# Scores of the first 1024 keys by 64-row products on the two halves of the TensorE array

## What was changed

In the first 1024 columns of a tile's scores, each 128-row product becomes products of 64 rows: the upper 64 rows of the array compute one bank of 512 keys, the lower 64 rows the other bank. Each half sums three terms (high x high, rest x high, high x rest); the term rest x rest is left out there. The last 128 columns stay as they were, with four terms. To bring the keys into place, the split on GpSimd (on VectorE for the first two pairs) writes the high parts of keys 0 to 511 and 512 to 1023 beside each other, and the rests beside each other, in three instructions in place of one for each part. In every second tile the order of the keys is rotated by 128, so the transposes read the probabilities from shifted places.

```diff
--- before.py
+++ after.py
@@ -127,6 +127,15 @@
     AV_LAST = {4: (0, 0), 7: (1, 0), 0: (2, 1), 2: (3, 1)}
     KEYS_A, KEYS_B = range(0, 5), range(5, NK)
     EARLY_KEYS = 1
+
+    LEFT, RIGHT = slice(0, D), slice(D, 2 * D)
+    K_PLACES = [(slice(0, 4), (slice(0, 4), LEFT), (slice(4, 8), LEFT)),
+                (slice(4, 8), (slice(0, 4), RIGHT), (slice(4, 8), RIGHT)),
+                (slice(8, 9), (slice(8, 9), LEFT), (slice(8, 9), RIGHT))]
+    HIGHS = len(K_PLACES) + 1
+    K_HIGH, K_LOW, K_BOTH = slice(0, 512), slice(512, 1024), slice(1024, S)
+    TOP, BOTTOM = "top", "bottom"
+    ROWS = {TOP: slice(0, D), BOTTOM: slice(D, P)}
     INV_AT = 512 - P
 
     def prep_round(s):
@@ -298,20 +307,22 @@
                 eng.wait_ge(kq_transposed, 9 * i - 9)
             if not (isinstance(i, int) and i < 1):
                 eng.wait_ge(kq_split, i)
-            raw = k_raw[par][:, :, :].rearrange("p h (j d) -> p (h j) d", d=D)
-            hl = k_hl[par][:, :, :, :].rearrange("p h j n -> p (h j) n")
+            raw4 = k_raw[par][:, :, :].rearrange("p h (j d) -> p h j d", d=D)
 
             ops.tensor_tensor(q_sum[:, :, :], q_raw[par][:, :, 0:D], q_raw[par][:, :, D:2 * D], ALU.add).then_inc(q_summed, 1)
-            ops.tensor_copy(hl[:, :, 0:D], raw).then_inc(high_chain, 1)
+            for n, (chunks, high, low) in enumerate(K_PLACES):
+                ops.tensor_copy(k_hl[par][:, :, high[0], high[1]], raw4[:, :, chunks, :]).then_inc(high_chain, 1)
             eng.wait_ge(q_summed, 2 * i + 1)
             eng.nop(nofuse=True)
             ops.tensor_scalar(q_sum[:, :, :], q_sum[:, :, :], 0.5 * D ** -0.5, None, ALU.mult).then_inc(q_summed, 1)
-            eng.wait_ge(high_chain, 2 * i + 1)
-            ops.tensor_tensor(hl[:, :, D:2 * D], raw, hl[:, :, 0:D], ALU.subtract)
+            for n, (chunks, high, low) in enumerate(K_PLACES):
+                eng.wait_ge(high_chain, HIGHS * i + n + 1)
+                eng.nop(nofuse=True)
+                ops.tensor_tensor(k_hl[par][:, :, low[0], low[1]], raw4[:, :, chunks, :], k_hl[par][:, :, high[0], high[1]], ALU.subtract)
             eng.wait_ge(q_summed, 2 * i + 2)
             eng.nop(nofuse=True)
             ops.tensor_copy(q_hl[par][:, :, 0:D], q_sum[:, :, :]).then_inc(high_chain, 1)
-            eng.wait_ge(high_chain, 2 * i + 2)
+            eng.wait_ge(high_chain, HIGHS * i + HIGHS)
             ops.tensor_tensor(q_hl[par][:, :, D:2 * D], q_sum[:, :, :], q_hl[par][:, :, 0:D], ALU.subtract).then_inc(kq_split, 1)
 
         def split_v(eng, ops, i, par):
@@ -535,11 +546,27 @@
 
                 col, n = SC_PARTS[buf][part]
                 out = sc[:, SC_AT[buf] + col:SC_AT[buf] + col + n]
-                heads = [(s if s < MIX else s + 1, 0 if s < MIX else 1)] if s != MIX else [(MIX, 0), (MIX + 1, 1)]
-                terms = [(x, qc, h) for qc, h in heads for x in (qT[par], qTs[par])]
+                terms = [(x, qc, h) for qc, h in heads_of(s) for x in (qT[par], qTs[par])]
                 for m, (x, qc, h) in enumerate(terms):
-                    last = nc.tensor.matmul(out, x[:, qc * P:(qc + 1) * P], kT[par][:, h, col:col + n],
+                    last = nc.tensor.matmul(out, x[:, qc * P:(qc + 1) * P], kT[par][:, h, K_BOTH],
                                             start=m == 0, stop=m == len(terms) - 1)
+                return last
+
+            def heads_of(s):
+
+                return [(s if s < MIX else s + 1, 0 if s < MIX else 1)] if s != MIX else [(MIX, 0), (MIX + 1, 1)]
+
+            def both_halves(par, s, buf):
+
+                high = {TOP: qT[par], BOTTOM: qTs[par]}
+                low = {TOP: qTs[par], BOTTOM: qT[par]}
+                terms = [(x, qc, h, keys) for qc, h in heads_of(s) for x, keys in ((high, K_HIGH), (low, K_HIGH), (high, K_LOW))]
+                for m, (x, qc, h, keys) in enumerate(terms):
+                    for part, rows in enumerate((TOP, BOTTOM)):
+                        col, n = SC_PARTS[buf][part]
+                        out = sc[:, SC_AT[buf] + col:SC_AT[buf] + col + n]
+                        last = nc.tensor.matmul(out, x[rows][ROWS[rows], qc * P:(qc + 1) * P], kT[par][ROWS[rows], h, keys],
+                                                start=m == 0, stop=m == len(terms) - 1)
                 return last
 
             def main_scores(i, par, s):
@@ -549,8 +576,7 @@
                     pe.wait_ge(q_swapped, 32 * i + 32)
                 if not (isinstance(T, int) and T < 2):
                     pe.wait_ge(exp_done, T - 1)
-                scores(par, s, 0, (par + s) % 2)
-                scores(par, s, 1, (par + s) % 2).then_inc(own_scores, 1)
+                both_halves(par, s, (par + s) % 2).then_inc(own_scores, 1)
 
             def product(G, g, par, keys, T_last, inverse=None):
 
@@ -575,7 +601,8 @@
                     pe.wait_ge(rest_done, 3 * T + r - 1)
                 for n in range(P_ROUND[r]):
                     j = ROUND * r + n
-                    last = nc.tensor.transpose(bank(buf, r)[:, n * P:(n + 1) * P], prob[buf][:, j * P:(j + 1) * P], ident[:, :])
+                    at = (j + buf) % NK * P
+                    last = nc.tensor.transpose(bank(buf, r)[:, n * P:(n + 1) * P], prob[buf][:, at:at + P], ident[:, :])
                 last.then_inc(p_transposed, 1)
 
             def multiply(i, par, s, start, T, part):
```

## The computation

```python
def _attn_ref(q, k, v):            # 4 batches, 8 heads, 1152 keys, head_dim 64, float32
    q_pool = q.reshape(B, H, S // 2, 2, D).mean(axis=3)      # 576 queries per head
    scores = 1.0 / np.sqrt(D) * np.matmul(q_pool, k.transpose(0, 1, 3, 2))
    scores = scores - np.max(scores, axis=-1, keepdims=True)
    attn = np.exp(scores)
    attn = attn / (np.sum(attn, axis=-1, keepdims=True) + 1e-09)
    return np.matmul(attn, v)

def reference(...):
    x = attention output, as 2304 tokens x 512
    x = _moe_ref(x, w_in, w_out)   # dense ELU feed-forward, 512 -> 2048 -> 512
    return _moe2_ref(x, ...)       # 8 experts, each token to one, 512 -> 1024 -> 512
```

## Where the time went without the edit

| | before |
|---|---|
| median of 3 executions | 1367.4 us (1365.31 to 1369.56) |
| span of the profiled execution | 1364.4 us |
| TensorE busy | 1295.2 us (95%) |
| VectorE busy | 883.3 us (65%) |
| ScalarE busy | 712.7 us (52%) |
| GpSimd busy | 415.4 us (30%) |

### Its profile

One profiled execution on the slowest core, in us unless ns is written; L12 is line 12 of the kernel. 1 busy time (PEld: TensorE's weight loads), 2 busy tenths in 40 slices (PEclk: granted clock), 3 DMA queues, 4 the chain that ended last, 5 costly groups with the idle time before them and its releaser, 6 DMA issues. The chain is left out here.

```text
span 1364.4 us, 23781 instructions
## 1 busy us (share of the span) xinstructions
PE 1295.2 (95%) x7590; PEld 1139.6 (84%) x7591; DVE 883.3 (65%) x1733; ACT 712.7 (52%) x1391; POOL 415.4 (30%) x323
## 2 busy tenths in 40 slices
PE   5999999999999999899999999999839999999996
PEld 4888888888888888798989898989638888888885
DVE  6888888888888888764656565656476615533251
ACT  5888888888888887643222222222335425342241
POOL 3444444444444410022222222222243313222131
PEclk9999999999999999899999999999959999999998
DMA  6133332222232210453010101000156614423110
GB/s 198 52 90 90 89 89 89 89 89 89 89 89 89 89 55 19 162 166 108 1 47 0 46 0 46 0 24 1 41 192 253 198 70 154 161 69 135 41 32 27
DMA packets 65697, 114.76 MB, mean 84 GB/s; under 512 B 5392, under 2 KB 31136, under 8 KB 65650
## 3 DMA queue, kind: packets, MB, share of 16 engines
q1 hardware_dynamic: 61138, 101.84, 23.3%
q0 software_dynamic: 4512, 12.33, 2.9%
HBM read 89.41 MB, written 16.61 MB: 78 GB/s over the span
## 5 line engine op out<-in xcount | busy, mean ns | idle before, releaser
L446 DVE TENSOR_TENSOR pT_l<-tp,pT_h 128x512 fp32r<-128x512 f32 (+1 forms) x432 | 229.4, 553 | 57.5 <-ACT pT_h L360 52.5
L360 ACT ACTIVATE pT_h<-tp 128x512 fp32r<-128x512 f32 (+1 forms) x432 | 205.0, 495 | 89.1 <-PE tp L578 84.6
L578 PE MATMUL tp<-ident,prob 128*128 128x128 f32 x1296 | 208.2, 280 | 4.3 <-DVE pT_l L446 1.6
L790 ACT ACTIVATE ex<-hid 128x384 f32<-128x384 f32 x96 | 47.2, 492 | 281.1 <-PE hid L880 281.1
L757 POOL TENSOR_TENSOR g_l<-g_f,g_h 128x384 fp32r<-128x384 f32 x96 | 98.4, 1025 | 302.1 <-ACT g_h L770 302.1
L541 PE MATMUL sc<-kT,qT 128*128 128x512 f32 (+1 forms) x480 | 178.2, 373 | 11.2 <-ACT prob L398 10.1
L452 DVE TENSOR_REDUCE own_max<-sc 128x1 f32<-128x1024 f32 x144 | 175.0, 1215 | 11.0 <-PE sc L541 11.0
L398 ACT ACTIVATE prob<-sc,neg_max 128x1152 f32<-128x1152 f32 x144 | 176.1, 1223 | 3.7 <-DVE negated L487 3.7
L564 PE MATMUL out_ps<-pT_h,v_hl 128*128 128x256 f32 (+1 forms) x576 | 171.7, 314 | 1.2 <-DVE x_raw L462 1.1
L541 PE MATMUL sc<-kT,qTs 128*128 128x512 f32 (+1 forms) x480 | 170.0, 356 | 0.0
L564 PE MATMUL out_ps<-pT_l,v_hl 128*128 128x256 f32 (+1 forms) x576 | 161.5, 297 | 0.0
(11 more groups left out here) (202 smaller groups left out, 2735.2 us busy)
## 6 DMA issues: line engine op xcount, KB each, us to landing
we_raw<-in_moe_w_dram SPq DMA_DIRECT2D x64, 512.0 KB, 4.3
qTs<-qT SPq DMA_DIRECT2D x32, 320.0 KB, 4.0
stage_k<-in_k_dram SPq DMA_DIRECT2D x16, 576.0 KB, 4.1
stage_q<-in_q_dram SPq DMA_DIRECT2D x16, 576.0 KB, 5.7
v_raw<-in_v_dram SPq DMA_DIRECT2D x16, 576.0 KB, 6.7
inv_bc<-rs_dram SPq DMA_DIRECT2D x32, 144.0 KB, 3.0
xT_dram<-x_out SPq DMA_DIRECT2D x16, 288.0 KB, 2.2
x_f<-xT_dram SPq DMA_DIRECT2D x6, 768.0 KB, 5.0
```

The lines of the kernel that those rows point to most:

```text
L360: nc.scalar.activation(pT_h[:, j:j + n, at:at + P], bank(odd, r)[:, 0:n * P].rearrange("p (j n) -> p j n", n=P), ACT.Copy).then_inc(high_d ...
L446: nc.vector.tensor_tensor(pT_l[:, j:j + n, at:at + P], bank(odd, r)[:, 0:n * P].rearrange("p (j n) -> p j n", n=P), pT_h[:, j:j + n, at:at ...
L578: last = nc.tensor.transpose(bank(buf, r)[:, n * P:(n + 1) * P], prob[buf][:, j * P:(j + 1) * P], ident[:, :])
L790: nc.scalar.activation(ex[:, fc % RING, :], hid[fc % RING][:, 0:N], ACT.Exp).then_inc(ex_ready, 1)
```

## Forecast, written ahead of the run

The prediction took TensorE to set the pace in the attention stage, busy 352.99 of 360 us. Saved slots of 37 us, less 14 for the mode and 3 for waits, gave 20 us: 1347 us, range 1329 to 1374.

## Measured

Run time went up by 0.62%.

The changed kernel takes 1375.96 us (1375.23 to 1376.48), the one before 1368.11 us with its runs beside it: a ratio of 1.0062, 95% interval 1.0047 to 1.0076. It is slower by 8 us, where 20 us less was forecast.

What follows compares the result with a forecast made beforehand.

Steps and rivals of the forecast that it cites:

- the halves run side by side: First 1024 score columns, attention stage: two 64-row products share one slot, leaving 30 of 40 slots per pair of heads.
- The weight loads, six per tile: Score products on TensorE: six loads need about 0.66 us, beside three slots of 0.69 us.
- The slower outcome that was named: Score products: halves do not overlap, six in turn for four add 74 us, 1441 us; slower in all had chance 0.19.
- the work moved to GpSimd is free: Splitting of keys on GpSimd: it has room, being busy for 146.24 of 360 us.
- the price of the mode, 14 us: Score blocks on TensorE: leaving the new mode costs an estimated 0.1 us per tile, 14 us over 144 tiles.
- the loss to waits, 3 us: Attention stage: some tiles will wait for VectorE and ScalarE, idle only 51 and 65 us; an estimated 3 us.
- The full saving, 37 us: Attention-stage scores: ten slots of 0.23 us saved, 2.3 us per pair of heads, 37 us over 16 pairs.

## Looking back

### Why the prediction was wrong

**What happened, in one line.** Putting the array into the 64-row mode and back in each of the 144 tiles costs more than the saved slot brings, and the kernel is slower by 8 us. With the keys split in three pieces, the rotation and all four terms the kernel took 1366.39 us in 128-row products and 1406.34 us in 64-row products, so the mode costs 40 us there; without the fourth term the latter is the changed kernel, 1375.96 us, so the slot brings 30 us back. Taken in the other order the shares differ: the kernel before with the slot left out, in 128-row products, took 1355.77 us, which is 12 us faster, and the changed kernel is 20 us above that. The price of the mode and the worth of the slot depend on each other, 40 against 30 us or 20 against 12; in either order the mode costs more.

**Right: the halves run side by side.** It was forecast that two 64-row products would take one slot. In the trace after, they start 0.01 us apart and, behind the first pair of a block, the pairs follow each other at 0.23 us, as single 128-row products did. The weight loads, six per tile, kept that pace. The slower outcome that was named, products in turn for 1441 us, did not occur; the kernel is slower for another reason. The Trainium skill, "TensorE: Matmul & The Clock Gate", in The mechanism of its Part 3, says that tiles overlap; the trace agrees for 64 rows, with 0.01 us between the starts.

**Right: the work moved to GpSimd is free.** With the three pieces and the rotated keys but 128-row products the time was 0.999 of before (0.998 to 1.0), while GpSimd worked 151.76 us in place of 146.24 of the 360 us.

**Wrong: the price of the mode, 14 us.** By itself the saved slot made the kernel 12 us faster; with the mode it is 8 us slower. The estimate of 0.1 us per tile was taken from the 0.08 us by which the first score product behind the transposes holds back the next one, and counted once, for leaving the mode. Measured with four slots it is 40.0 us, 0.28 us per tile, and with three slots 20.2 us, 0.14 per tile. The timeline shows it at both ends: 0.17 us more to the first pair, 0.12 more than three slots need from the first pair to the next product (0.09 of it behind the last pair) and 0.11 more to the product behind that. These are 0.40 us per tile on TensorE, more than the time of the whole kernel shows; a part is hidden. With three slots it fits that TensorE had waited for VectorE anyway (19.6 us without the mode, 5.2 with it, in a stretch of 360 us); where the rest is hidden is not shown. The prediction had no term for the entry. What the rows show with it is a late weight load: before, the load for the first value product ran under the last score product (304.79 under 304.78); after, it starts at 307.16 with its product at 307.17, 0.32 us behind the last pair's start. At both ends the weight loads pause for nothing that the profile shows of another engine, 15.7 us ahead of the scores and 30.6 us behind them in 360 us. Entering the mode a second time in 128 tiles, with the same products, cost another 41.7 us, 0.33 us each, of which TensorE's own rows show 0.29 to 0.30; so the price goes by the change and not by the product. The Trainium skill, "TensorEngine Tiling (Array Packing)", section Key Properties, says that changing the tiling mode drains TensorE, and gives no price; the trace agrees that a change costs time, 0.40 us per tile on TensorE, but does not show whether it is a drain. The prediction named that sentence and sized it by a neighbouring effect of 0.08 us.

**Wrong: the loss to waits, 3 us.** The full saving, 37 us, was put on the path of the end because TensorE was busy for 353 of 360 us. With three 128-row products per tile in place of four, and no 64-row product at all, the kernel took 1355.77 us: 12 of 37 us. So even a mode change at no price would have brought about 12 us, as that run has it, and not 34. In that kernel the transposes of keys begin 2.04 us behind the first probability transpose, since they wait for the bank that VectorE empties (59 waits, 19.6 us in 360); the kernel before needs 2.12. A busy share of 98% hid that TensorE, ScalarE and VectorE run in one loop: TensorE transposes the probabilities into banks, the other two empty them, and TensorE waits for the empty bank and for the results. The two terms do not stand apart either: inside the 64-row mode, where TensorE is later, the same slot was worth 30.4 us. Together the two took 37 + 8 = 45 us, where 14 + 3 = 17 had been put in; either one alone, at the larger of its measured sizes, would have turned the forecast of 20 us faster into one of a kernel slower by a few us (37 - 40 - 3, or 37 - 14 - 25).

**What stays open.** Which wait holds the loop near 1352 us is not settled. Four value products in place of two ahead of the transposes of keys, meant to fill the wait for the bank, brought the three-product kernel from 1355.77 to 1352.06 us only, and that wait went over into one ahead of the probability transposes (8.0 to 21.4 us). The same move made the changed kernel slower by 10.6 us, which I had not expected and which no run explains. Whether the array drains or the loads are only kept from running ahead was not told apart; the rows show the late load and the late product together.

### What to carry to other kernels

Here three pairs of 64-row products per entry saved one slot of 0.23 us and cost 0.40 us on TensorE, so at this price a block needs at least two saved slots per entry. Only the mixed tile, with two, came out ahead on TensorE, by 0.16 us; longer blocks were not run. Count the changes of mode before the slots, and see whether the weight loads on both sides still run ahead. And price a saving on the busiest engine by leaving that work out, not by its busy share: leaving a slot out gave 12 us where the count of slots said 37. Two terms of a sum that act on the same loop are best measured in both orders, as 40 against 30 us and 20 against 12 show.

### What the runs showed of the hardware that was not expected

- One change from 128-row to 64-row products and back costs about 0.40 us per block on TensorE in the timeline (0.17 on the way in, 0.03 inside the block, 0.20 on the way out), 0.28 us per block of four slots and 0.14 per block of three over the whole kernel, and the first weight load behind a change does not run under the product before.
- Two 64-row products in the rounded float32 format, each with its own bank, run at the pace of one 128-row product of 512 columns (0.23 us a pair), with the weight loads behind a block's first one hidden inside the block.
